# When layer 1's weights are split: in layer 0's last block, or in layer 1's own first

## What was changed

Piece n of w_in of layer 1 is split two slots ahead of its first use, piece n of w_out in the slot of the same number, three ahead of its first use. So w_in's pieces 16 and 17 are split in the last two slots of layer 0's last block, and all others in layer 1's first block; before, 15 pieces of w_in and 12 of w_out were split in layer 0's last block, the rest in the first four slots of layer 1. The order of the loads follows.

```diff
             LAYERS = 2
+            AHEAD = 2
...
                 at = j if (layer, t) == (0, NBLK - 1) else j + FT if (layer, t) == (1, 0) else -1
-                due = [(FT + at - 1, "in")] if 1 <= at <= FT else []
-                return due + ([(FT + at - FLAG - 1, "out")] if FLAG + 1 <= at <= FT + FLAG else [])
+                due = [(at + AHEAD, "in")] if FT <= at + AHEAD < 2 * FT else []
+                return due + ([(at, "out")] if FT <= at < 2 * FT else [])
...
-                for j in range(FT + FLAG):
+                for j in range(FT + 1):
                     if j < FT:
                         load_w(sp, FT + j, "in")
-                    if j >= FLAG:
-                        load_w(sp, FT + j - FLAG, "out")
+                    if j:
+                        load_w(sp, FT + j - 1, "out")
```

## The computation

```python
x = attention(q, k, v)                    # 4 x 8 heads, 1152 keys, 576 pooled queries
h = x @ w_in;  x = (h * cos(h)) @ w_out   # layer 0
h = x @ w_in2                             # layer 1
g = where(h > 0, h, exp(min(h, 0)) - 1)
out = g @ w_out2
```

## Baseline

| | |
|---|---|
| time, median of 3 runs | 1318.46 us (1318.22 to 1321.24) |
| the profiled execution's own time | 1318.26 us |
| its span in the trace | 1316.4 us |
| TensorE matmul busy | 1257.0 us, 95% |
| VectorE busy | 829.2 us, 63% |
| ScalarE busy | 639.3 us, 49% |
| GpSimd busy | 517.6 us, 39% |
| mean granted TensorE clock | 0.995 |

### Profiler output for the unedited kernel

One profiled execution on the slowest core, in us unless ns is written; L12 is line 12 of the kernel. 1 busy time (PEld: TensorE's weight loads), 2 busy tenths in 40 slices (PEclk: granted clock), 3 DMA queues, 4 the chain that ended last, 5 costly groups with the idle time before them and its releaser, 6 DMA issues.

```text
span 1316.4 us, 25695 instructions
## 1 busy us (share of the span) xinstructions
PE 1257.0 (95%) x9808; PEld 1102.9 (84%) x9808; DVE 829.2 (63%) x1599; ACT 639.3 (49%) x1201; POOL 517.6 (39%) x582
## 2 busy tenths in 40 slices
PE   5899999999999988999999999998999999999998
PEld 4677777777777758999999999988999999999997
DVE  2777777777777858877767676897343434343432
ACT  3666776777677645544444343555232323232322
POOL 5666677777776626611111111475111111111110
PEclk9899999999999999999999999999999999999999
DMA  3223222332222103200000000231000000000000
GB/s 90 71 76 105 56 56 55 88 89 58 74 55 56 51 1 104 73 1 1 0 0 0 0 0 0 73 113 57 1 24 2 18 6 12 12 8 16 0 24 25
DMA packets 85915, 51.07 MB, mean 39 GB/s; under 512 B 40512, under 2 KB 75328, under 8 KB 85824
## 3 DMA queue, kind: packets, MB, share of 16 engines
q1 hardware_dynamic: 85824, 49.82, 14.1%
HBM read 45.09 MB, written 4.72 MB: 38 GB/s over the span
## 4 chain that ended last, share of the span: by engine, by line
PE 49%; DVE 8%; POOL 3%; ACT 1%; issue 1%; DMA 0%; POOLq 0%; ACTq 0%; DVEq 0%
PE y_ps L850 25%; PE h_ps L827 24%; DVE act_out L1014 3%; DVE act_out L1021 1%; POOL arg L804 1%; DVE act_out L1007 1%; DVE act_out L1029 1%; DVE arg L996 1%; POOL w_out_late_lo L789 1%; POOL w_in_late_lo L789 1%; ACT act_out L917 0%; DVE x_lo L989 0%; ACT x_hi L971 0%; ACT g_hi L934 0%; DMA stage<-in_moe_w_out_dram 0%
## 5 line engine op out<-in xcount | busy, mean ns | idle before, releaser
L594 DVE TENSOR_SCALAR_CACHE_REDUCE probs<-score_ps 128x1152 f32<-128x1152 f32 x144 | 190.4, 1356 | 86.8 <-PE score_ps L400 86.8
L342 POOL TENSOR_SCALAR probs<-probs,exp_inv 128x1152 f32<-128x1152 f32 x144 | 175.6, 1231 | 127.7 <-DVE exp_inv L586 127.7
L934 ACT ACTIVATE g_hi<-act_out 128x384 fp32r<-128x384 f32 x192 | 100.9, 525 | 244.7 <-DVE act_out L1029 203.4
L1001 DVE TENSOR_SCALAR arg<-h_ps 128x384 f32<-128x384 f32 x96 | 53.5, 558 | 233.6 <-PE h_ps L827 233.6
L549 ACT ACTIVATE probs<-probs,neg_max 128x1152 f32<-128x1152 f32 x144 | 180.9, 1258 | 28.3 <-DVE probs L594 28.3
L827 PE MATMUL h_ps<-x_hi,w_in_late_lo 128*128 128x384 f32 x576 | 193.4, 336 | 0.0
L827 PE MATMUL h_ps<-x_hi,w_in_late_hi 128*128 128x384 f32 x576 | 193.4, 336 | 0.0
L827 PE MATMUL h_ps<-x_lo,w_in_late_hi 128*128 128x384 f32 x576 | 193.1, 335 | 0.0
L804 POOL TENSOR_SCALAR act_out<-act_out 128x384 f32<-128x384 f32 x96 | 51.2, 533 | 341.8 <-ACT act_out L926 341.8
L439 PEld LDWEIGHTS ring_ps<-ident,probs 64*128 64x128 f32 x2592 | 126.1, 139 | 54.0 <-issue 30.5
L804 POOL TENSOR_SCALAR arg<-arg 128x384 f32<-128x384 f32 x96 | 63.2, 659 | 261.2 <-DVE arg L996 261.2
(11 more groups left out here) (90 smaller groups left out, 2880.6 us busy)
## 6 DMA issues: line engine op xcount, KB each, us to landing
k_raw<-in_k_dram SPq DMA_DIRECT2D x32, 288.0 KB, 4.2
v_raw<-in_v_dram SPq DMA_DIRECT2D x32, 288.0 KB, 3.1
q_raw<-in_q_dram SPq DMA_DIRECT2D x32, 256.0 KB, 3.7
stage<-in_moe_w_in_dram SPq DMA_DIRECT2D x32, 256.0 KB, 2.7
stage<-in_moe_w_out_dram SPq DMA_DIRECT2D x32, 256.0 KB, 2.6
out_dram<-stage SPq DMA_DIRECT2D x12, 192.0 KB, 2.2
out_dram<-stage SPq DMA_DIRECT2D x12, 128.0 KB, 2.3
q_raw<-in_q_dram SPq DMA_DIRECT2D x32, 32.0 KB, 3.6
```

Of the source, the lines that this page charges most:

```text
L342: nc.gpsimd.tensor_scalar(probs[:, r, hd, :], probs[:, r, hd, :], exp_inv[:, r, hd:hd + 1], 1.0, ALU.mult, ALU.mult).then_inc(probs_made, 1)
L594: nc.vector.tensor_scalar(probs[:, r, hd, :], score_ps[:, hd * S:(hd + 1) * S], -SCORE_SCALE, None, ALU.mult, ALU.min, accum_out=neg_max[: ...
L934: nc.scalar.activation(g_hi[:, j % HR, :], act_out[:, j % HR, :], ACT.Copy)\
```

## Forecast, written ahead of the run

TensorE was taken to bound both layers, except layer 0's last block, where VectorE slowed beside GpSimd's subtractions. TensorE's 8.2 us idle minus 1.3 us at the passage gave 6.9 us less: 1311.6 us, likely 1309.8 to 1315.

## Timing with the edit

New time over old: 0.9965, so close to no change.

The changed kernel took 1314.12 us (median of 20 runs, 1309.2 to 1317.41), the kernel before 1318.99 us (20 runs, 1316.11 to 1321.96). The ratio is 0.9965, with a 95% interval of 0.9956 to 0.9974: faster by 4.9 us, where 6.9 us were forecast.

What follows compares the result with a forecast made beforehand.

Steps and rivals of the forecast that it cites:

- What bounded the kernel: TensorE at 4.18 us a slot, except layer 0's last block: VectorE, stretched beside GpSimd's subtractions, about 4.86 us a slot.
- What could be won at most: TensorE's idle time, 7.33 us from 838 to 904 us plus about 0.9 up to 922 us: 8.2 us.
- That layer 1 hides the splits: Layer 1's first block: VectorE 3.0, ScalarE 2.3, GpSimd 3.5 us a slot, all under TensorE's 4.18, so splits are hidden.
- What stays: Two slots with one split each and the passage between the layers, ScalarE making two high parts before emptying y: 1.3 us.
- The sum: Whole kernel: 8.2 us winnable minus 1.3 us that stays, 6.9 us less, 1311.6 us.
- The strongest way to the other side: Stage's two buffers or GpSimd's order make layer 1's first 16 slots 0.6 us late each: about 1321 us; slower, chance 0.05.

## Review

### Why the prediction was right in direction and 2 us too large

**What bounded the kernel.** The forecast read layer 0's last block as VectorE's: GpSimd's two subtractions a slot stretch VectorE's instructions, and the slot grows from 4.18 to about 4.9 us. That was right, and taking the subtractions away from there is the main cause of the gain. (Of a slot's 4.89 us VectorE waits 0.41 for GpSimd's own step of the function, so the slot is a loop of VectorE's instructions and that one step.) With the kernel before unchanged but for GpSimd's low parts of layer 1 cut to 8 columns, it took 1307.16 us instead of 1318.07, and the VectorE instruction on two tensors in SBUF fell from 1.59 to 0.56 us. With only ScalarE's high parts cut to 8 columns, it took 1312.5 us: they shift when the subtractions start, and that VectorE instruction, caught by a subtraction, ends 0.42 us after it. The Trainium skill, page "GPSIMD Engine Reference", section Specifications, says that GpSimd shares SBUF interfaces with VectorE and contends with instructions that have two SBUF inputs or run in a 2-port mode. The traces agree on the two inputs: the instruction on two SBUF inputs (line 1014) took 1.59 us against 0.56, and `tensor_tensor` with an input in PSUM (line 1029) 0.55 beside a subtraction and without one. The one-input `tensor_scalar` in SBUF (line 1021) took 0.98 against 0.35; in which mode it runs no trace shows.

**What could be won at most.** The forecast added TensorE's idle time, 8.2 us. From the start of layer 0's last block to the second block of layer 1 the kernel before took 148.88 us and the one without the long subtractions 138.12: 10.8 us were there. The idle time in the stretch was indeed 8.3 us; the other 2.6 us stood in it as busy time, 140.62 us against 138.04 for the same matmuls. A stop costs more than its idle time: the first matmul behind one took 0.44 us, not 0.33, and the last one before it counts as busy for 0.33 us though the next could have started after 0.17.

```profile
891.86 0.44 PE L850 MATMUL y_ps<-g_hi,w_out_late_hi 128*128 128x384 f32 x1 [0.45 <-DVE g_lo L1039]
```

**That layer 1 hides the splits.** Right, once the block is under way: from 935 to 968.2 us TensorE was busy for all 33.20 us with two splits a slot beside it. The forecast loads (VectorE 3.0, ScalarE 2.3, GpSimd 3.5 us a slot of 4.18) all came out lower: 1.5, 1.9 and 2.7. VectorE's, with a stretch of 1.3 us carried over from layer 0, missed the most: it was busy for 11.63 us of this time, as in the kernel before without the splits (11.64). Its one instruction of a slot on two SBUF tensors began at 938.34, when GpSimd's second subtraction had just ended at 938.24, and took 0.55 us. That is a matter of timing: with y's copies put ahead of the high parts the same instruction took 0.66 us or more in each slot of that block, and 1.61 at the longest, against a median of 0.55 in the changed kernel.

**What stays: the step that failed.** The forecast left 1.3 us for the passage between the layers; 6.4 us were lost there. It named the place, ScalarE making two high parts before it empties y, but it named there neither a high part that waits for a late load nor a lower clock behind TensorE's wait. The split of layer 1's pieces now fell together with the hand-over of y: ScalarE stood 4.76 us for a piece of w_in that had landed late, TensorE waited 3.74 us for y, and then its granted clock was at half for its next matmuls, which cost 3.0 us more (9 + 12 matmuls in 7.19 instead of 4.18 us). With y's copies alone put ahead of the high parts, the changed kernel took 1309.22 us, 8.9 us less than the kernel before of its session, where the changed kernel had gained 4.9, with no such wait and the clock at 1.00 through the passage. With w_in's loads alone one place ahead it took 1308.88 us, 8.3 us less than the kernel before, and the wait was 2.54 us.

**The sum.** 8.2 - 1.3 = 6.9 us was forecast; it was 10.8 - 6.4 = 4.3 us in the traced stretch (rounded), and 4.9 us in the medians. Two terms were mis-sized, both on the low side, and they partly cancelled. That the time lies in the forecast's range is luck to that extent: 8.2 - 6.4 would have left 1.8 us, outside it.

**The strongest way to the other side**, all 16 slots late by the loads or GpSimd's order, did not come. Pieces of w_in did land late in later slots too, and ScalarE stood up to 2.0 us a slot for them from 935 to 968 us, but TensorE did not stop for it.

Open: how often the half clock falls in a run, and why there. The record ties part of the scatter to it: of the changed kernel's 20 runs (1309.2 to 1317.41 us) the 8 with a mean granted clock of 0.988 or less averaged 1315.5 us, the 9 with 0.991 or more 1312.4 us. Only one execution of each kernel has a trace.

### What to carry to other kernels

Work of an engine off the critical path can be worth moving for the sake of the engine that it disturbs: here it was not GpSimd's own busy share of 39% that mattered but what VectorE could not do beside it. When work moves to another stretch, look at what the receiving engine has behind it in program order: here ScalarE's wait for one load held y's copies behind it, and with them TensorE. Measure what a stop costs between two fixed points of the chain, not by adding idle times.

### What the runs showed of the hardware

After TensorE's 3.74 us wait the granted clock was at half (1.2 of 2.4 GHz). Busy time by stretch, changed kernel:

```profile
911.00:913.00 2.00, 0.00 (x0) 0.00 (x0) 0.00 (x0) 1.65 (x4) 0.08 (x1) 1.00 0.21 60
914.00:916.00 2.00, 2.00 (x5) 1.61 (x6) 1.13 (x2) 1.32 (x4) 1.76 (x2) 0.50 0.13 35
918.00:920.00 2.00, 2.00 (x8) 2.00 (x7) 0.00 (x0) 0.00 (x0) 2.00 (x3) 0.51 0.64 180
920.00:921.00 1.00, 1.00 (x7) 1.00 (x7) 0.00 (x0) 0.00 (x0) 0.50 (x1) 1.00 0.55 164
```

It came back near 920 us. The length of the wait alone did not decide it: TensorE of the kernel before waited 2.50 us up to 901.62 us and its clock stayed at 1.00, while with w_in's loads one place ahead a wait of 2.54 us was followed by a mean clock of 0.81 from 904 to 913 us, and in the kernel before with the high parts of layer 1 cut to 8 columns a wait of 2.02 us by a clock of 0.50 from 842 to 845 us. The row of the first:

```profile
901.62 0.44 PE L850 MATMUL y_ps<-g_hi,w_out_late_hi 128*128 128x384 f32 x1 [2.50 <-DVE g_lo L1039]
```

VectorE's instruction on two SBUF tensors (line 1014 of the kernel before, 0.56 us undisturbed), caught by a GpSimd subtraction, ended 0.42 us after the subtraction's end, whether it had begun 0.12 us into it (the kernel before) or 0.54 us (with short high parts). So it is a hold to the end of GpSimd's instruction and not a slower rate beside it.
